# Token mix: part of the contraction as seven block products (Strassen's scheme)

**Trace summary.** The page is one execution under the profiler, slowest core; times in us unless marked ns, Lnnn a source line. Parts: engine busy times, 40 slices in busy tenths (PEclk is TensorE's granted clock), DMA queues, the critical chain, the costliest instruction groups (busy, mean ns, idle before and its releaser), DMA issues.

```text
span 379.2 us, 6028 instructions
## 1 busy us (share of the span) xinstructions
PE 371.2 (98%) x2490; PEld 346.7 (91%) x2490; DVE 185.0 (49%) x265; ACT 131.4 (35%) x213; POOL 110.7 (29%) x82
## 2 busy tenths in 40 slices
PE   7799999999999999999999999999999999999996
PEld 6687787778999999999999998898899999999996
DVE  2647885666598243121354551551360238267514
ACT  1346765667572301111131412455227211202100
POOL 4344985613899210000033510129015000000000
PEclk9999999999999999999999999999999999999999
DMA  8956364540244200000002230005000000000314
GB/s 288 368 170 197 113 188 148 147 162 0 85 135 143 85 28 2 0 2 0 2 25 87 83 84 2 0 2 165 28 2 0 0 2 0 3 1 2 130 38 166
DMA packets 15292, 29.21 MB, mean 77 GB/s; under 512 B 1824, under 2 KB 4000, under 8 KB 15264
## 3 DMA queue, kind: packets, MB, share of 16 engines
q1 hardware_dynamic: 14688, 28.19, 22.9%
q10 hardware_dynamic: 576, 0.63, 0.5%
HBM read 25.67 MB, written 3.15 MB: 76 GB/s over the span
## 4 chain that ended last, share of the span: by engine, by line
PE 91%; issue 3%; POOL 2%; DMA 1%; DVE 1%; ACT 1%; ACTq 0%; POOLq 0%; DVEq 0%
PE bank L445 55%; PE ypair L445 19%; PE bank L420 8%; PE bank L353 3%; PE ypair L394 3%; PE bank L407 1%; PE ypair L384 1%; POOL qs L811 1%; DMA qdec<-in_q_decay 1%; PE bank L368 1%; POOL ks L823 1%; DVE am L684 1%; POOL zr L830 0%; ACT ring L583 0%; ACT whole L556 0%
## 5 line engine op out<-in xcount | busy, mean ns | idle before, releaser
L445 PE MATMUL bank<-wtok,ring 128*128 128x384 f32 x432 | 78.6, 334 | 0.0
L445 PEld LDWEIGHTS bank<-wtok,ring 128*128 128x128 f32 x432 | 75.3, 188 | 0.1
L445 PE MATMUL bank<-wsg_hi,ring 128*128 128x384 f32 x144 | 38.3, 334 | 0.0
L836 POOL TENSOR_TENSOR win_lo<-stage,win_hi 128x512 fp32r<-128x512 f32 x8 | 13.2, 1660 | 74.6 <-ACT win_hi L599 74.6
L702 DVE TENSOR_TENSOR ring<-x,ring 128x768 fp32r<-128x768 f32 x16 | 17.6, 1103 | 32.2 <-ACT ring L583 32.2
L583 ACT ACTIVATE ring<-x 128x768 fp32r<-128x768 f32 x16 | 13.5, 846 | 46.3 <-PE bank L445 46.3
L445 PE MATMUL ypair<-wtok,ring 128*128 128x384 f32 x144 | 28.5, 334 | 0.0
L836 POOL TENSOR_TENSOR wtok<-stage,wtok 128x768 fp32r<-128x768 f32 x12 | 25.6, 2162 | 7.5 <-ACT wtok L599 7.5
L702 DVE TENSOR_TENSOR ring<-zi,ring 128x512 fp32r<-128x512 f32 x12 | 16.0, 1355 | 23.0 <-ACT ring L583 23.0
L445 PEld LDWEIGHTS bank<-wsg_hi,ring 128*128 128x128 f32 x144 | 26.1, 188 | 0.0
L445 PEld LDWEIGHTS ypair<-wtok,ring 128*128 128x128 f32 x144 | 25.3, 188 | 0.0
(11 more groups left out here) (109 smaller groups left out, 749.9 us busy)
## 6 DMA issues: line engine op xcount, KB each, us to landing
q_in<-in_qT SPq DMA_DIRECT2D x12, 256.0 KB, 3.9
kT_in<-in_kT SPq DMA_DIRECT2D x12, 256.0 KB, 3.7
v_in<-in_v SPq DMA_DIRECT2D x12, 256.0 KB, 2.9
outT<-x SPq DMA_DIRECT2D x16, 192.0 KB, 1.9
k_in<-in_k SPq DMA_DIRECT2D x11, 256.0 KB, 4.0
stage<-in_w_tok_rT SPq DMA_DIRECT2D x6, 384.0 KB, 4.1
stage<-in_w_tok_iT SPq DMA_DIRECT2D x6, 384.0 KB, 3.0
stage<-in_w_sgT SPq DMA_DIRECT2D x6, 384.0 KB, 3.1
```

Of the source, the lines that this page charges most:

```text
L445: mm = pe.matmul(banks[n][:, 0:cols], still[a], move[w], start=(k == 0 and j == 0), stop=(k == p.k - 1 and j == 2))
L836: pool.tensor_tensor(lo, stage[:, (n + DT) % STAGE, 0:src.shape[1]], hi, ALU.subtract).then_inc(w_ready, 1)
```

**Starting point.**

- time, median of 3 runs: 379.49 us
- the profiled execution's own time, and its span: 380.93 us, 379.2 us
- TensorE busy (matmul): 371.2 us, 98% of the span
- VectorE busy: 185.0 us, 49%
- ScalarE busy: 131.4 us, 35%
- GpSimd busy: 110.7 us, 29%
- the chain that ended last: TensorE 91%, issue 3%, GpSimd 2%, others under 2% each
- granted TensorE clock: 0.995 of full speed

**Computes.**

```python
theta = x @ w_theta
zr, zi = x * np.cos(theta), x * np.sin(theta)
y = np.einsum('ts,bsd->btd', w_tok_r, zr) + np.einsum('ts,bsd->btd', w_tok_i, zi)
u = x + y
x = u + np.maximum(u @ w_ch, 0.0)
```

**Modification.** Four of the twelve tiles (0, 1, 3 and 4 of zr) are contracted as before, for both batches. The other eight tiles make a 2x2 block problem: two halves of the contraction (4 tiles each), two halves of the output tokens, and the two batches as the two columns. It is done in seven products of 4 tiles by 4 banks by 3 matmuls, four of which go on adding into banks that hold an earlier product, and VectorE adds the banks to x once after each product. GpSimd forms the sums of weight blocks (S1 to S4) in the staging buffers, and VectorE forms the sums of tiles (t1 to t4). The phases behind the mix take batch 1 first. Of the diff, the parts for loading order and the renumbering of later phases are left out.

```diff
-        wtok = at("wtok", [P, 2 * CHUNKS, 2, S], F32R, at_tok)
+        KT, PLAIN = 4, (0, 1, 3, 4)
+        wtok = at("wtok", [P, len(PLAIN), 2, S], F32R, at_tok)
+        aop = at("aop", [P, 4, KT, 2, HALF], F32R, at_tok + len(PLAIN) * 2 * S * 4)
+        t2_out = at("t2_out", [P, KT, D], F32, at_wc)
...
-        add_weights("mix", [(rows(w, n), wtok[:, j * CHUNKS + n, 0, :], wtok[:, j * CHUNKS + n, 1, :])
-                            for j, w in enumerate((w_tok_rT, w_tok_iT)) for n in range(CHUNKS)])
+        add_weights("mix", [(rows(w_tok_rT, c), wtok[:, n, 0, :], wtok[:, n, 1, :]) for n, c in enumerate(PLAIN)])
...
+        A11A12, S2S1, S3S4, A22 = 0, KT, 2 * KT, 3 * KT
...
+        def cut(n, second, first_half, last_half):
+            w, c = (w_tok_iT, n + second * 3) if n < 3 else (w_tok_rT, 2 + second * 3)
+            return rows(w, c)[:, first_half * HALF:(last_half + 1) * HALF]
...
+        for c in range(KT):
+            add_load(("job", A11A12 + c), [cut(c, 0, 0, 0), cut(c, 1, 0, 0)], (aop_ready, A11A12 + c + 1))
+        for c in range(KT):
+            add_load(("job", S2S1 + c), [cut(c, 0, 0, 1)], (aop_ready, S2S1 + c + 1))
+            add_load(("beside", S2S1 + c), [cut(c, 1, 1, 1)], (s1_ready, c + 1))
+        for c in range(KT):
+            add_load(("job", S3S4 + c), [cut(c, 0, 0, 1)], (aop_ready, S3S4 + c + 1))
+            add_load(("beside", S3S4 + c), [cut(c, 1, 0, 1)], (s4_ready, c + 1))
+        for c in range(2):
+            add_load(("job", A22 + c), [cut(2 * c, 1, 1, 1), cut(2 * c + 1, 1, 1, 1)], (aop_ready, A22 + c + 1))
...
+        def z(k, second, b):
+            part, c = (zi, k + second * 3) if k < 3 else (zr, 2 + second * 3)
+            return part[:, b * CHUNKS + c, :]
+        def made(k, second, b):
+            return (zi_ready, b * CHUNKS + k + second * 3 + 1) if k < 3 else (zr_ready, b * CHUNKS + 2 + second * 3 + 1)
+        def t1_out(k):
+            return zr[:, PLAIN[k], :]
+        def t3_out(k):
+            return zr[:, CHUNKS + PLAIN[k], :]
+        def right(product, k):
+            def block(second, b):
+                return z(k, second, b), made(k, second, b)
+            return {1: block(0, 0), 2: block(1, 0), 3: block(1, 1),
+                    5: (t1_out(k), (t1_ready, k + 1)),
+                    6: (t2_out[:, k, :], (t2_ready, k + 1)),
+                    7: (t3_out(k), (t3_ready, k + 1)),
+                    4: (z(k, 1, 0), (t4_ready, k + 1))}[product]
...
+        PRODUCTS = (
+            (1, 0, 0, True, A11A12, (0, 0)),
+            (2, 1, 4, True, A11A12, (0, 0)),
+            (6, 2, 0, False, S2S1, (0, 1)),
+            (5, 3, 4, True, S2S1, (1, 1)),
+            (7, 0, 0, False, S3S4, (1, 1)),
+            (3, 1, 4, False, S3S4, (0, 1)),
+            (4, 2, 0, False, A22, (1, 0)),
+        )
+        ORDER = (1, 0)
         for b in range(B):
             add_phase("mix", b, tiles_of("mix", b), 2 * DT, "dve")
-        for b in range(B):
...
+        for product, slot, bank0, fresh, job0, (half, b) in PRODUCTS:
+            p = add_phase("tok", b, [right(product, k) for k in range(KT)], DT, "dve", bank0)
+            p.product, p.slot, p.fresh, p.job0, p.half = product, slot, fresh, job0, half
+            p.earlier = [x_added[b, m, half] for m in range(DT)]
+            for m in range(DT):
+                x_added[b, m, half] = p.evac0 + m + 1
...
+                    if p.name == "tok":
+                        f = slice(n * P, (n + 1) * P)
+                        still = (hi[:, f], lo[:, f])
+                        move, cols = (aop[:, p.slot, k, 0, :], aop[:, p.slot, k, 1, :]), HALF
...
-                        mm = pe.matmul(banks[n][:, 0:cols], still[a], move[w], start=(k == 0 and j == 0),
-                                       stop=(k == p.k - 1 and j == 2))
+                        mm = pe.matmul(banks[p.bank0 + n][:, 0:cols], still[a], move[w],
+                                       start=(k == 0 and j == 0 and (p.name != "tok" or p.fresh)),
+                                       stop=(k == p.k - 1 and j == 2), skip_group_check=(p.name == "tok"))
...
+            def operand(job):
+                act.wait_ge(*stage_of["job", job][1])
+                if S2S1 <= job < S3S4:
+                    act.wait_ge(s2_ready, job - S2S1 + 1)
+                if S3S4 <= job < A22:
+                    act.wait_ge(s4_ready, job - S3S4 + 1)
+                if job == A11A12:
                     act.wait_ge(zr_ready, NCH)
                     act.wait_ge(zi_ready, NCH)
...
+                if job == S3S4:
+                    act.wait_ge(bank_full, phases[B + 1].full0 + DT)
+                if job == A22:
+                    act.wait_ge(bank_full, phases[B + 2].full0 + DT)
+                act.activation(operand_tile(job, 0), raw(job), ACT.Copy).then_inc(aop_hi_ready, 1)
...
+            then = {4: A11A12, 5: A11A12 + 1, 6: A11A12 + 2, 7: A11A12 + 3,
+                    8: S2S1, 9: S2S1 + 1, 10: S2S1 + 2, 11: S2S1 + 3,
+                    19: S3S4, 20: S3S4 + 1, 21: S3S4 + 2, 22: S3S4 + 3, 23: A22, 24: A22 + 1}
             for p, until in zip(phases, split_until):
                 while r < until:
                     split(r)
-                    if n_split < first["in_v"] or r >= mix_over and n_split < first["sg"]:
+                    if r in then:
+                        operand(then[r])
...
+            def t1(k):
+                dve.wait_ge(split_lo, k + 1)
+                dve.wait_ge(*made(k, 0, 1))
+                dve.tensor_tensor(t1_out(k), z(k, 0, 1), z(k, 0, 0), ALU.subtract).then_inc(t1_ready, 1)
+            def t2(k):
+                if k == 0:
+                    dve.wait_ge(theta_done, NCH)
+                dve.wait_ge(t1_ready, k + 1)
+                dve.wait_ge(*made(k, 1, 1))
+                dve.tensor_tensor(t2_out[:, k, :], z(k, 1, 1), t1_out(k), ALU.subtract).then_inc(t2_ready, 1)
+            def t3(k):
+                dve.wait_ge(split_lo, KT + k + 1)
+                dve.tensor_tensor(t3_out(k), z(k, 1, 1), z(k, 0, 1), ALU.subtract).then_inc(t3_ready, 1)
+            def t4(k):
+                dve.wait_ge(split_lo, PRODUCT_TILE0 + KT + k + 1)
+                dve.wait_ge(t2_ready, k + 1)
+                dve.tensor_tensor(z(k, 1, 0), z(k, 1, 0), t2_out[:, k, :], ALU.subtract).then_inc(t4_ready, 1)
...
                     split(r)
+                    if KT <= r < 2 * KT:
+                        if r == KT:
+                            dve.wait_ge(zi_ready, NCH)
+                        t1(r - KT)
+                        t2(r - KT)
+                    if 2 * KT <= r < 3 * KT:
+                        t3(r - 2 * KT)
+                    if 4 * KT <= r < 5 * KT:
+                        t4(r - 4 * KT)
                     r += 1
...
+                    elif p.name == "tok":
+                        dve.wait_ge(dve_evac, p.earlier[n])
+                        dve.tensor_tensor(xs, banks[p.bank0 + n][:, 0:HALF], xs, ALU.add).then_inc(dve_evac, 1)
...
+            def operand_low(job):
+                pool.wait_ge(aop_hi_ready, job + 1)
+                pool.tensor_tensor(operand_tile(job, 1), raw(job), operand_tile(job, 0), ALU.subtract).then_inc(aop_ready, 1)
+            def s1_s2(k):
+                (w, w_in_place), (v, v_in_place) = stage_of["job", S2S1 + k], stage_of["beside", S2S1 + k]
+                pool.wait_ge(*w_in_place)
+                pool.wait_ge(*v_in_place)
+                pool.tensor_tensor(stage[:, w, HALF:S], stage[:, w, HALF:S], stage[:, v, 0:HALF], ALU.add).then_inc(s1_ready, 1)
+                pool.wait_ge(s1_ready, k + 1)
+                pool.tensor_tensor(stage[:, w, 0:HALF], stage[:, w, HALF:S], stage[:, w, 0:HALF],
+                                   ALU.subtract).then_inc(s2_ready, 1)
+            def s3_s4(k):
+                (w, w_in_place), (v, v_in_place) = stage_of["job", S3S4 + k], stage_of["beside", S3S4 + k]
+                pool.wait_ge(*w_in_place)
+                pool.tensor_tensor(stage[:, w, 0:HALF], stage[:, w, 0:HALF], stage[:, w, HALF:S],
+                                   ALU.subtract).then_inc(s3_ready, 1)
+                pool.wait_ge(*v_in_place)
+                pool.tensor_tensor(stage[:, v, 0:HALF], stage[:, v, 0:HALF], stage[:, v, HALF:S],
+                                   ALU.subtract).then_inc(s4_begun, 1)
+                pool.wait_ge(s3_ready, k + 1)
+                pool.wait_ge(s4_begun, k + 1)
+                pool.tensor_tensor(stage[:, w, HALF:S], stage[:, v, 0:HALF], stage[:, w, 0:HALF], ALU.add).then_inc(s4_ready, 1)
...
+            for k in range(KT):
+                operand_low(A11A12 + k)
+            for k in range(KT):
+                s1_s2(k)
+                operand_low(S2S1 + k)
+            s3_s4(0)
+            for k in range(KT):
+                if k + 1 < KT:
+                    s3_s4(k + 1)
+                operand_low(S3S4 + k)
+            operand_low(A22)
+            operand_low(A22 + 1)
```

(145 more changed lines are left out.)

**Effect.** Change in run time: +2.6%.

The kernel with the change takes 387.65 us, the median of four runs (387.03 to 390.02); the kernel before takes 378.67 us in runs of the same session (376.75 to 379.73). The ratio is 1.0255, with a 95% interval of 1.0191 to 1.0318. It became 9 us slower: on the side that was forecast, inside the range, and 5.7 us above the 382 us named.

A forecast was written before the change was run, and what follows sets the result against it. The prediction took TensorE to bound the mix and set 10 to 11 us of new waits against 8.3 us saved, about 2.5 us longer: 382 us, range 373 to 389 us, with 0.46 for slower by over 0.5%.

The forecast's parts named there:

- Saving of 8.3 us by 48 matmuls fewer: Token mix on TensorE: 576 matmuls fall to 528; the 48 that go are worth 8.3 us, all on the path.
- 1 us for the first batch's late tiles: Mix, first batch: its third and fourth tiles come late and cost 1 us of new wait.
- 3 us because VectorE does splits and tile sums ahead of its adds: First 17 us phase: five splits and six sums precede VectorE's adds; the second phase finds banks full, 3 us.
- 1 to 2 us of wait at the first of the seven products: Mix, at the first product: 1 to 2 us of new wait.
- 1 us where a product's fourth tile queues behind VectorE's adds: Mix products: the fourth tile queues behind the bank adds on VectorE, 1 us of new wait.
- 3 us of wait for S3 and S4, in the product that uses them: S3/S4 await free staging buffers (4.1 us load, sums, subtract); their product waits some 3 us for its last tiles.
- 10 to 11 us of new waits: Whole mix: all new waits together, set against 8.3 us saved, so about 2.5 us longer.
- VectorE and GpSimd disturb each other: Mix: a VectorE split costs 0.69 us alone, 2.1 to 2.3 us while GpSimd runs 2.2 us subtracts back to back.

**Why the prediction was right on the side and short on the size.**

**The cause.** With the change the token mix takes 110.83 us instead of 99.86 us, although it has 48 matmuls fewer. Most of the new time is one chain. ScalarE works in program order, and the change puts the rounding of the summed weight tiles S3 and S4, needed one product later, ahead of the splits of data tiles (a rounding by ScalarE, then a subtract by VectorE) that the running product needs. GpSimd makes the last of these sums late, since they wait for a load into a staging buffer that an earlier tile gives back late. TensorE stood still for 8.8 us in a product that uses neither S3 nor S4, ran the next 48 matmuls in 11.3 us instead of 8.5 us at a lower clock, and then waited 1.8 us more for a split that came behind the load and rounding of the last weight block (A22) on ScalarE, and behind two slow splits and four bank adds on VectorE. That is 13.4 us. With the same work and only ScalarE's and GpSimd's order changed, the kernel took 375.22 us instead of 387.65 us, 0.9934 of the kernel before (0.9899 to 0.9968), and its mix 98.18 us; with ScalarE's order alone changed it took 378.41 us, and its mix 101.47 us.

**The sum of the mix.** 528 matmuls at 8.32 us for 48 are 91.5 us. Four waits (for a late tile, for VectorE's adds, the long one and the one behind A22) are 1.0 + 2.4 + 8.8 + 1.8 = 14.0 us, slower matmuls behind two of them 1.65 + 2.8 us, and four times some 0.16 us lie between the usual start of the next matmul and the recorded end of the last one, from which a wait counts: 110.6 us, against 110.83 us measured.

**Saving of 8.3 us by 48 matmuls fewer: right.** A product of 48 took 8.32 us from its start to the next one's (128.29 to 136.61 us in the trace), the pace of before.

**1 us for the first batch's late tiles: right,** 1.03 us.

**3 us because VectorE does splits and tile sums ahead of its adds: right in kind, a little small.** TensorE waited 2.39 us for the adds, and needed 4.77 us for the next 18 matmuls instead of 3.12 us, at a granted clock of 0.60 from 110 to 114 us. Together 4.0 us; the prediction had no term for the clock. With the tile sums cut to 8 columns the wait was gone and the mix 2.7 us shorter, as new waits of 1.5 us came in the second of the seven products.

**1 to 2 us of wait at the first of the seven products: wrong,** there was none. Ahead of it VectorE's sums and splits took between 0.68 and 2.34 us, as GpSimd paused about 1 us before each of its wide subtracts, and the adds came in time.

**1 us where a product's fourth tile queues behind VectorE's adds: right in kind.** It came once, in the product behind the long wait, as the 1.8 us told above, where A22's late rounding had its part in it. With both orders changed 0.59 us of such a wait was left, one product later.

**3 us of wait for S3 and S4, in the product that uses them: the step that failed.** The chain of the supply was named rightly: loads of 3 to 4 us, sums of about 1 us each and a subtract of about 2 us, strung on staging buffers. It was taken to end at TensorE's wait for the weights. It ended at ScalarE, which rounds those weights and also splits every data tile, in one order; so the wait came one product earlier, ahead of the 48 matmuls (8.3 us) that would have hidden most of it. With ScalarE's order alone changed, the wait for these weights, in the product that uses them, was 2.61 us: the 3 us were about right for the supply and left out the queue that the supply blocks. The lowered clock behind it was left out too.

**The whole.** 10 to 11 us of new waits were forecast against 8.3 us saved; 19.3 us of waits and slower matmuls came. The forecast's own terms (1, 3, 1 to 2, 1 and 3 us) add up to 9 to 10 us, not 10 to 11, and so to some 380 to 381 us instead of 382. That is near what the kernel took with ScalarE's order alone changed, 1.002 of the kernel before: what the prediction had in its sum makes about no change. A slowdown clear of noise came from the queue on ScalarE, which it did not have; so the right side was in part luck, and the time lies inside the range because the range was wide. The mix grew by 11.0 us and the median by 9.0 us. Against 19 later runs of the kernel before (377.73 us) the median is 9.9 us longer. The part ahead of the mix ended between 89.45 and 92.25 us in five profiles of kernels that share it, so the 1 us that is left can't be settled. That VectorE and GpSimd disturb each other is true (2.2 to 2.3 us for an operation that takes 0.68 us alone), but as a price of the change it is the smaller part: with nearly all of the tile sums' work cut the mix was 2.7 us shorter.

**What to carry to other kernels.**

When an engine in program order both feeds the running stage and prepares a later one, put each late preparation behind everything that the running stage still needs; else the wait for a load becomes a wait of the matmuls (8.8 us here), under the name of an engine that was itself waiting. To find the cause of a wait follow it back: here the releaser in the view of waits was VectorE, idle for 5.4 us before ScalarE, idle for 6.8 us before GpSimd, idle for 3.3 us before a load. And price saved matmuls by the waits of the new supply: the same scheme gives 2.5 us or costs 9 us by the order of instructions on ScalarE and GpSimd alone.

**What the runs showed of the hardware that was not expected.**

A wait of TensorE can cost more than its length. The windows of the kernel after behind its wait of 2.39 us, around its longest, and behind that of 1.77 us (stretch: us, busy us and instructions of PE, PEld, DVE, ACT, POOL, then the granted clock, the DMA share and GB/s):

```profile
110.00:114.00 4.00, 4.00 (x15) 4.00 (x16) 4.00 (x9) 0.80 (x1) 3.03 (x3) 0.60 0.21 49
...
150.00:157.50 7.50, 7.50 (x44) 7.26 (x42) 0.38 (x1) 1.37 (x2) 4.84 (x4) 1.00 0.31 98
157.50:166.30 8.80, 0.08 (x1) 0.00 (x0) 3.16 (x6) 1.36 (x2) 5.46 (x5) 0.76 0.28 89
166.30:170.00 3.70, 3.65 (x11) 3.69 (x12) 0.15 (x1) 1.36 (x2) 2.08 (x2) 0.50 0.79 233
170.00:174.00 4.00, 4.00 (x18) 4.00 (x18) 3.17 (x2) 2.81 (x5) 3.10 (x3) 0.72 0.55 178
174.00:177.60 3.60, 3.60 (x22) 3.33 (x20) 3.60 (x6) 2.61 (x6) 3.60 (x3) 1.00 0.49 142
...
179.40:183.70 4.30, 4.28 (x25) 4.30 (x26) 4.04 (x6) 0.00 (x0) 0.90 (x1) 1.00 0.38 127
```

The granted clock fell to 0.50, the lower of its two levels (1.2 of 2.4 GHz), while TensorE stood still, stayed there for the first matmuls and was back at 1.00 by 174 us; the 48 matmuls behind the wait cost 2.8 us extra. Shorter waits did the same: 2.39 us was followed by 0.60 from 110 to 114 us and 1.65 us extra, 2.61 us (with ScalarE's order changed) by 0.52 and 1.6 us extra. After waits of 1.03 and 1.77 us the clock stayed at 1.00. GpSimd suffers beside VectorE too: its half-wide sums took 1.0 us where VectorE stood idle (at 160.69 us) or added banks to x (at 111.02 us), and up to 1.46 us beside VectorE's splits (at 132.31 us).
